# Reordering GpSimd's splits in a first attention stage and moving a top-2 gate's ranking from VectorE to GpSimd

## The chip, the core and the metric

The kernel runs as one program on one core of a Trainium2 chip. Its engines work side by side and meet only at semaphores: TensorE (PE in the profile, its weight loads PEld), VectorE (DVE), ScalarE (ACT), GpSimd (POOL), and the sync engine (SP), which here issues nearly all DMAs. The metric is the device time of one execution in microseconds (us).

## The reference

Three blocks are computed in a row, in float32, for 4 sequences of 576 tokens and width 512:

```python
# 1. causal attention, 8 heads of 64, with a decay bias
cum = np.cumsum(np.maximum(s, 0.0), axis=-1)
bias = -(cum[:, :, :, None] - cum[:, :, None, :])
scores = np.where(causal, -1e9, scale * (q @ k.T) + np.minimum(bias, 0.0))
x = softmax(scores) @ v
# 2. token mixing and a hidden layer of 2048
u = x + (x.T @ U @ V).T
x = u + np.maximum(u @ w_ch1, 0.0) @ w_ch2
# 3. four attention experts of width 64, the best two of four per token
logits = x @ w_gate
topk = np.argpartition(-logits, 2, axis=-1)[..., :2]
w = exp(sel - sel.max()); w /= w.sum() + 1e-9       # sel: the two logits chosen
for e in range(4):
    ye = softmax(causal(scale * (x @ wq[e]) @ (x @ wk[e]).T)) @ (x @ wv[e]) @ wo[e]
    out += (weight of e among the two chosen, else 0) * ye
```

## The kernel before

All products keep nearly full float32 precision: an operand is split into a rounded high part and the low remainder, and three matmuls (high by high, high by low, low by high) replace one. So every tile that TensorE multiplies needs a copy (high part) and a subtraction (low part) ahead of it, and these are what ScalarE, VectorE and GpSimd mostly do.

**Stage one (phase A)** is the first attention. A step of the loop (`body_a`, lines 1508 and following for VectorE) handles two pairs of heads, `u` = 0 and 1; there are 16 pairs. In a pair each of its two heads has five score tiles ("S", u, h, i), in the order of `ORDER`. Per tile TensorE makes the scores, VectorE adds the bias and takes the row minimum (`dve_min`, L1392), ScalarE takes the exponential (`act_exp`, L1118), TensorE transposes two tiles later (L817), ScalarE and VectorE write the transposed tile's high and low parts (L1131, L1403), and TensorE multiplies with V one head later (L843). Between the score tiles TensorE also transposes q and k of the next pair: six units ("N", u, "K" or "Q", part), L908 and L913. These read `cut`, a single buffer of the high and low parts of q and k, which GpSimd writes (`cut_qk`, L636 and L638) once all six units of the pair before have been transposed. GpSimd also splits V of the next pair (`split_v` L625, then L686), once the pair before last has finished its products with V, and scales finished rows (`scale_rows`, L706). The order of these on GpSimd is written out in `values_a`: V, then `cut_pair`, then `scale_rows`.

**Stage two** is the mixing and the hidden layer, from about 320 to 752 us. **Stage three (phase C)** is the expert attention: four steps, one for each sequence ("body" 0 to 3), each with two pairs of experts, so four heads a, b, c, d in this order, of five score tiles each. Their order for TensorE, ScalarE and VectorE is one list, `SEQ_C`. In it stand the projections of k and q (K[1] and Q[1] in head a, K[0] and Q[0] of the next sequence in head d), the values V[0] to V[4] of the next sequence (in c and d, the last just ahead of tile d[2]), the output tiles OUT and the row factors RB. V holds 260 columns: 256 values and the four gate logits. ScalarE copies each V tile into `ve` (L1308). After the last one VectorE runs `gate_ranks` (L1650 to L1664): 13 small operations over 5 x 4 logits a partition, each waiting for the one before by the semaphore `gate_step`. They give the rank of each expert, the mask of the best two, and logits minus the largest. ScalarE takes `gate_exp` after tile a[0], and VectorE makes `gate_weights` (five operations, L1670 to L1674) after tile a[2]. Both stand a head or more ahead of where the weights are used: `dve_invert` in head c. GpSimd splits `ve` into V's parts (`values_c`, L625 and L759) once the last V tile is copied.

K[0] of the next sequence has to pass VectorE (`qk_unit`, L1462 for K, L1459 for Q) before the sync engine can exchange the halves of K through a DMA (KX, L508). The next sequence's first score tile (L797) waits for that DMA and for the last Q[0] unit.

Before the loop of phase C the same things stand in a prologue: V[0] to V[4], K[0] and Q[0] of sequence 0, with `gate_ranks(0)` on VectorE ahead of its K and Q units.

## Time and profile before

| | |
|---|---|
| time, three runs | 1050.11, 1050.15 and 1052.22 us, median 1050.15 |
| the profiled execution | 1050.81 us, its span 1048.0 us |
| busy, share of the span | PE 89%, PEld 75%, DVE 49%, ACT 46%, POOL 16% |
| phase A | from the start to about 320 us |
| stage two | 320 to 752 us, PE busy 300.0 of 300 us in its middle |
| phase C | 752 us to the end, PE busy 81 to 87% in its stretches of 50 us from 800 to 1000 us |
| chain that ended last, whole span | PE 72%, DVE 8%, issue 7%, POOL 6%, ACT 2%, DMA 2% |
| largest line of another engine in the chain | POOL cut L638 3% |

The share of busy time is a mean over three stages. What a change in one stage is worth has to be read in that stage. Spans on POOL are rough, and the ends of matmuls are modelled.

### The profile page before, as it was taken

How to read it: one execution, taken by the hardware profiler on the slowest of the kernel's cores; microseconds unless marked ns; L12 is line 12 of the kernel's file. 1: busy time of each engine (PE TensorE's matmuls, PEld its weight loads, DVE VectorE, ACT ScalarE, POOL GpSimd, SP SyncE). 2: the span in 40 equal slices, each digit the busy share in tenths (PEclk: the TensorE clock that was granted, in tenths of full speed). 3: DMA queues.
4: the chain of work that ended last, by engine and by line, in shares of the span. 5: the costliest groups of instructions: out<-in, count | busy, mean ns of one | idle time of the engine just before them, and what ended most of it. 6: DMA issues, size and time to landing. Idle time of an engine off the chain costs nothing.

```text
span 1048.0 us, 17035 instructions
## 1 busy us (share of the span) xinstructions
PE 937.5 (89%) x5372; PEld 782.4 (75%) x5372; DVE 518.2 (49%) x1362; ACT 478.7 (46%) x1206; POOL 167.1 (16%) x157
## 2 busy tenths in 40 slices
PE   7899898989967899999999999999879779779785
PEld 4777676767755688888888888889877768768674
DVE  4777777777755743321131131122356664756662
ACT  3777777777754433211111011111336565556572
POOL 4434435253412000000000000000112020020000
PEclk8999999999997999999999999999988989889898
DMA  8545454444300133300000000000000001011111
GB/s 197 137 101 122 113 124 113 106 114 100 87 12 21 52 110 101 81 1 0 1 1 1 1 1 1 1 1 1 1 24 23 24 24 46 23 33 35 46 46 45
DMA packets 90532, 54.10 MB, mean 52 GB/s; under 512 B 67280, under 2 KB 75472, under 8 KB 90480
## 3 DMA queue, kind: packets, MB, share of 16 engines
q1 hardware_dynamic: 89280, 53.13, 19.7%
q8 instruction: 31, 0.51, 0.2%
q10 hardware_dynamic: 1200, 0.30, 0.1%
q14 instruction: 21, 0.17, 0.1%
HBM read 34.46 MB, written 4.79 MB: 37 GB/s over the span
## 4 chain that ended last, share of the span: by engine, by line
PE 72%; DVE 8%; issue 7%; POOL 6%; ACT 2%; DMA 2%; SPq 1%; POOLq 0%; DVEq 0%; ACTq 0%
PE slot L773 9%; PE slot L774 9%; PE slot L775 9%; PE ptp L773 6%; PE ptp L774 6%; PE ptp L775 6%; PE ptp L817 6%; PE O L843 5%; PE slot L797 4%; POOL cut L638 3%; PE slot L798 3%; PE slot L908 2%; DMA KX<-QK 2%; PE slot L872 2%; POOL cut L636 1%
## 5 line engine op out<-in xcount | busy, mean ns | idle before, releaser
L1118 ACT ACTIVATE Pb<-biased,row_min 64x576 f32<-64x576 f32 (+4 forms) x240 | 144.9, 604 | 132.0 <-DVE row_min L1392 129.7
L1278 ACT ACTIVATE hhi<-ptp 128x512 fp32r<-128x512 f32 (+1 forms) x80 | 44.4, 555 | 324.4 <-PE ptp L775 324.4
L1592 DVE SCALAR_TENSOR_TENSOR hlo<-ptp,hhi 128x512 fp32r<-128x512 f32 (+1 forms) x80 | 51.0, 638 | 282.6 <-ACT hhi L1278 282.6
L817 PE MATMUL ptp<-identf,Pb 128*128 128x128 f32 (+1 forms) x720 | 117.0, 272 | 30.3 <-issue 29.0
L797 PE MATMUL slot<-QK 128*128 128x288 f32 (+4 forms) x288 | 105.6, 371 | 24.2 <-DMA KX<-QK 19.1
L1403 DVE TENSOR_TENSOR PTlo<-ptp,PThi 128x320 fp32r<-128x320 f32 (+4 forms) x240 | 116.6, 487 | 16.4 <-ACT PThi L1131 11.5
L1392 DVE CUSTOM_DVE_ANT_0 biased<-slot,ncum 64x576 f32<-64x576 f32 (+4 forms) x160 | 86.6, 541 | 70.8 <-PE slot L801 60.5
L773 PE MATMUL slot<-hhi,w2hi 128*128 128x512 f32 (+1 forms) x320 | 117.8, 368 | 0.3 <-DVE hlo L1592 0.3
L775 PE MATMUL ptp<-uhi,w1lo 128*128 128x512 f32 (+1 forms) x320 | 117.7, 368 | 0.0
L773 PE MATMUL ptp<-uhi,w1hi 128*128 128x512 f32 (+1 forms) x320 | 117.7, 368 | 0.0
L775 PE MATMUL slot<-hhi,w2lo 128*128 128x512 f32 (+1 forms) x320 | 117.7, 368 | 0.0
L774 PE MATMUL ptp<-ulo,w1hi 128*128 128x512 f32 (+1 forms) x320 | 117.7, 368 | 0.0
L774 PE MATMUL slot<-hlo,w2hi 128*128 128x512 f32 (+1 forms) x320 | 117.7, 368 | 0.0
L817 PEld LDWEIGHTS ptp<-identf,Pb 128*128 128x128 f32 (+1 forms) x720 | 74.6, 145 | 51.5 <-issue 45.4
L1131 ACT ACTIVATE PThi<-ptp 128x320 fp32r<-128x320 f32 (+4 forms) x240 | 102.7, 428 | 3.5 <-PE ptp L817 2.0
L798 PE MATMUL slot<-KX,QK 128*128 128x288 f32 (+4 forms) x288 | 92.9, 327 | 0.0
L843 PE MATMUL O<-PThi,Vhl 128*128 128x512 f32 (+4 forms) x240 | 90.8, 388 | 0.0
L797 PEld LDWEIGHTS slot<-QK 128*128 128x128 f32 x288 | 57.8, 201 | 34.4 <-issue 15.6
L1392 DVE CUSTOM_DVE_ANT_0 biased<-slot,zmask 64x576 f32<-64x576 f32 (+4 forms) x80 | 43.3, 542 | 67.0 <-PE slot L798 65.1
L843 PE MATMUL O<-PTlo,Vhl 128*128 128x512 f32 (+4 forms) x240 | 75.5, 337 | 0.0
L737 POOL MEMSET x2hi<- 128x256 f32 x1 | 0.3, 312 | 431.8 <-PE slot L775 431.8
L773 PEld LDWEIGHTS slot<-hhi,w2hi 128*128 128x128 f32 x320 | 60.4, 189 | 10.4 <-DVE hlo L1592 0.5
(165 smaller groups left out, 1855.8 us busy)
## 6 DMA issues: line engine op xcount, KB each, us to landing
KX<-QK SPq DMA_DIRECT2D x48, 288.0 KB, 3.9
ncum<-neg_cum SPq DMA_DIRECT2D x32, 288.0 KB, 4.6
qkn<-in_q SPq DMA_DIRECT2D x32, 128.0 KB, 2.9
vn<-in_v SPq DMA_DIRECT2D x32, 128.0 KB, 3.7
w1raw<-in_moe_w_ch SPq DMA_DIRECT2D x16, 256.0 KB, 2.8
w2raw<-in_moe_w_ch SPq DMA_DIRECT2D x16, 256.0 KB, 3.1
out<-osb SPq DMA_DIRECT2D x16, 256.0 KB, 2.0
qkn<-in_k SPq DMA_DIRECT2D x30, 128.0 KB, 2.5
```

Of the source, the lines that this page charges most:

```text
L773: pe.matmul(out_ap, a[0], b[0], start=first, stop=False)
L774: pe.matmul(out_ap, a[0], b[1], start=False, stop=False)
L775: return pe.matmul(out_ap, a[1], b[0], start=False, stop=last)
L797: pe.matmul(dst, QK[u][:, h, qs], QK[u][:, 2 + h, ks], start=True, stop=False)
L798: last = pe.matmul(dst, QK[u][:, h, qs], KX[u][:, h, ks], start=False, stop=not masked)
L817: last = pe.transpose(ptp[n % 2][:, j * w:(j + 1) * w], Pb[i][0:w, j * P:(j + 1) * P], identf[0:w, 0:w])
L843: last = pe.matmul(out_, Vhl[u][:, j, h, :], p[h][:, j * KSTEP + lo:j * KSTEP + S], start=j == 0 and p is PThi, stop=j == NT - 1 and p is ...
L1118: act.activation(Pb[i][0:w, 0:n], biased[0:w, m % 2, 0:n], ACT.Exp, bias=row_min[0:w, m % 10:m % 10 + 1], scale=-1.0, accum_out=row_sum[u] ...
L1131: last = act.activation(pt_tile(PThi[h], i, w), ptp[n % 2][:, 0:(i + 1) * w].rearrange("p (j w) -> p j w", w=w), ACT.Copy)
L1392: dve.tensor_tensor_reduce(out=shape(biased[0:w, m % 2, 0:n]), in0=src, in1=shape(bias_of(w, i, n)), scale=1.0, scalar=BIG, op0=ALU.add, o ...
L1403: last = dve.tensor_tensor(pt_tile(PTlo[h], i, w), ptp[n % 2][:, 0:(i + 1) * w].rearrange("p (j w) -> p j w", w=w), pt_tile(PThi[h], i, w) ...
L1592: dve.scalar_tensor_tensor(out=hlo[f % 2][:, 0:n], in0=hidden_bank(c, f), scalar=0.0, in1=hhi[f % 2][:, 0:n], op0=ALU.max, op1=ALU.subtrac ...
```

## The change

In phase A `cut_pair` now stands ahead of the V split for every pair, and no longer only for the very first. `scale_rows` stays last.

In phase C `gate_ranks` moves from VectorE to GpSimd, ahead of the V split in `values_c`. Instead of comparing two tensors, GpSimd subtracts them and then compares with zero. It forms the largest logit as a sum over the expert of rank 0. So 13 operations become 19, of which 18 are followed by a wait for themselves on the new semaphore `rank_step`. The constant `rank0` (four memsets) is set by GpSimd too. `gate_exp` moves from tile a[0] to b[0] and `gate_weights` from a[2] to b[2].

```diff
             def values_a(d, kind):
                 for u in range(2):
                     pair = at(u, 2, d)
-                    if kind == "first" and u == 0:
+
+                    if kind != "last" or u == 0:
                         cut_pair(kind, u, d)
                     pool.wait_ge(v_in[u], at(48, 48, d))
                     dst = split_v(pool, phA, u, pair, vn[u][:, :, :, :], kind == "first")
@@
                     if kind == "first" and u == 0:
                         select_rows(0)
-                    elif kind != "last" or u == 0:
-                        cut_pair(kind, u, d)
@@
+            def gate_ranks(batch):
+
+                steps = 18
+                step = [0]
+                x = ve[:, :, NQ:NV]
+                top, rank, largest = g1[:, 0, :].unsqueeze(2), gw[:, 2], gw[:, 0]
+
+                def chain(ins):
+                    step[0] += 1
+                    ins.then_inc(rank_step, 1)
+                    pool.wait_ge(rank_step, at(step[0], steps, batch))
+                    hold(pool)
+
+                chain(pool.tensor_copy(rank, rank0[:, :, :]))
+                for n in range(1, E):
+                    wins = ge[:, :, 0:E - n]
+                    chain(pool.tensor_tensor(wins, x[:, :, 0:E - n], x[:, :, n:E], ALU.subtract))
+                    chain(pool.tensor_single_scalar(wins, wins, 0.0, ALU.is_ge))
+                    chain(pool.tensor_tensor(rank[:, :, n:E], rank[:, :, n:E], wins, ALU.add))
+                    chain(pool.tensor_tensor(rank[:, :, 0:E - n], rank[:, :, 0:E - n], wins, ALU.subtract))
+
+                chain(pool.tensor_single_scalar(largest, rank, 0.5, ALU.is_lt))
+                chain(pool.tensor_tensor(largest, largest, x, ALU.mult))
+                chain(pool.tensor_tensor(largest[:, :, 0:2], largest[:, :, 0:2], largest[:, :, 2:4], ALU.add))
+                chain(pool.tensor_tensor(top, largest[:, :, 0:1], largest[:, :, 1:2], ALU.add))
+                chain(pool.tensor_single_scalar(gw[:, 3], rank, 1.5, ALU.is_lt))
+                assert step[0] == steps
+                pool.tensor_tensor(gw[:, 0], x, top.to_broadcast([P, NT, E]), ALU.subtract).then_inc(gate_in, 1)
+
@@
             def values_c(d, kind):
                 wait_values(pool, kind, d)
+                if kind != "first":
+
+                    pool.wait_ge(gate_step, at(0, 5, d))
+                hold(pool)
+                gate_ranks(d)
@@
-                        if x[1:] == (0, 0, 0):
+                        if x[1:] == (0, 1, 0):
                             gate_exp(d)
@@
-            gate_ranks(0, "first")
@@
-                        if (u, h, i) == (0, 0, 2):
+                        if (u, h, i) == (0, 1, 2):
                             gate_weights(d)
@@
-                    elif x_ == V[-1]:
-                        gate_ranks(d + 1, "middle")
```

GpSimd in the loop of phase A, the half with `u` = 0, before (Vhl is the split V, cut the split q and k, xT the scaled rows; ISA and REGISTER_ALU are waits and counts):

```order
L620 ISA
L625 CAST Vhl_59<-vn_81 128x5x2x64
L685 REGISTER_ALU
L686 TENSOR_TENSOR Vhl_59<-vn_81,Vhl_59 128x5x128
L631 ISA
L632 ISA
L636 CAST cut<-qkn_79 128x20x64
L637 REGISTER_ALU
L638 TENSOR_TENSOR cut<-qkn_79,cut 128x20x64
```

The same place now:

```order
L633 ISA
L637 CAST cut<-qkn_79 128x20x64
L638 ISA
L639 TENSOR_TENSOR cut<-qkn_79,cut 128x20x64
L685 ISA
L621 ISA
L626 CAST Vhl_59<-vn_81 128x5x2x64
L687 REGISTER_ALU
L688 TENSOR_TENSOR Vhl_59<-vn_81,Vhl_59 128x5x128
```

The two instructions of `cut` moved past the two of V, and with them their wait for the transposes.

VectorE in head d of phase C before, from the middle of the ranking to the first K unit (gw, ge and g are the gate's small tiles; the L1392 rows are tile d[2]):

```order
L1660 TENSOR_TENSOR gw<-gw,ge 128x5
L1661 TENSOR_TENSOR gw<-gw,ge 128x5
L1663 TENSOR_SCALAR gw<-gw 128x20
L1664 TENSOR_TENSOR gw<-ve,g_125 128x20
L1392 ISA biased,row_min<-slot,zmask 128x256
L1392 ISA row_min 128x1
L1403 TENSOR_TENSOR PTlo_53<-ptp,PThi_51 128x3x128
L1421 TENSOR_TENSOR summed_61<-O,low_part 64x512
L1454 TENSOR_TENSOR y<-summed_61,norm 128x576
L1462 TENSOR_TENSOR QK_55<-slot,QK_55 64x288 x2
```

The same place now, from the end of tile d[1] (the same instructions stand 39 lines further down in the file):

```order
L1431 ISA row_min 128x1
L1442 TENSOR_TENSOR PTlo_53<-ptp,PThi_51 128x128
L1431 ISA biased,row_min<-slot,zmask 128x256
L1431 ISA row_min 128x1
L1442 TENSOR_TENSOR PTlo_53<-ptp,PThi_51 128x3x128
L1460 TENSOR_TENSOR summed_61<-O,low_part 64x512
L1493 TENSOR_TENSOR y<-summed_61,norm 128x576
L1501 TENSOR_TENSOR QK_55<-slot,QK_55 64x288 x2
```

All 13 gate operations between tiles d[1] and d[2] are gone, and with them the wait for the last `ve` copy.

GpSimd in the prologue of phase C before:

```order
L748 MEMSET yhi_130 128x64
L749 MEMSET ylo_131 128x64
L625 CAST Vhl_59<-ve 128x5x2x64
L759 TENSOR_TENSOR Vhl_59<-ve,Vhl_59 128x5x128
L765 TENSOR_TENSOR x2lo<-xT,x2hi 128x576 x3
```

And now, from the last steps of the ranking on:

```order
L773 TENSOR_SCALAR gw<-gw 128x20
L774 TENSOR_TENSOR gw<-gw,ve 128x20
L775 TENSOR_TENSOR gw<-gw 128x5x2
L776 TENSOR_TENSOR g_125<-gw 128x5
L777 TENSOR_SCALAR gw<-gw 128x20
L779 TENSOR_TENSOR gw<-ve,g_125 128x20
L626 CAST Vhl_59<-ve 128x5x2x64
L798 TENSOR_TENSOR Vhl_59<-ve,Vhl_59 128x5x128
L804 TENSOR_TENSOR x2lo<-xT,x2hi 128x576 x3
```

The V split now stands behind all 19 operations of the ranking, in the prologue as in the loop.

## Rows read from the trace of the kernel before

**Rows 1.** Busy time in a window of phase A: PE, PEld, DVE, ACT, POOL.

```profile
63.34:246.44 183.10, 164.20 (x1152) 130.13 (x1150) 136.43 (x412) 141.12 (x391) 77.75 (x51) 1.00 0.47 113
```

**Rows 2.** Waits from 20 to 320 us: total us, times, longest.

```profile
PE slot L908 <- POOL cut L638: 11.5, 12, 1.1
...
PE slot L908 <- issue: 1.0, 1, 1.0
```

**Rows 3.** Timeline of POOL, one pair of phase A: start, us, what.

```profile
173.19 0.72 POOL L625 CAST Vhl<-vn 128x640 fp32r<-128x640 f32 x1 [10.39 <-PE O L843]
173.99 1.55 POOL L686 TENSOR_TENSOR Vhl<-vn,Vhl 128x640 fp32r<-128x640 f32 x1
175.48 1.26 POOL L636 CAST cut<-qkn 128x1280 fp32r<-128x1280 f32 x1
176.82 2.94 POOL L638 TENSOR_TENSOR cut<-qkn,cut 128x1280 fp32r<-128x1280 f32 x1
179.71 1.42 POOL L706 TENSOR_TENSOR xT<-summed,norm 128x576 f32 x1
```

**Rows 4.** Timeline of PE, the same pair.

```profile
172.95 0.33 PE L913 MATMUL slot<-identf,cut 64*128 64x64 f32 x2
...
179.90 0.63 PE L908 MATMUL slot<-identf,cut 128*128 128x128 f32 x4 [1.09 <-POOL cut L638]
...
192.47 0.30 PE L827 MATMUL ptp<-PThi,Vhl 128*128 128x64 f32 x1
```

**Rows 5.** Timeline of DVE, the same pair.

```profile
182.17 0.16 DVE L1432 TENSOR_SCALAR row_sum<-row_sum 128x10 f32<-128x10 f32 x1
```

**Rows 6.** Timeline of DVE, prologue of phase C.

```profile
767.70 0.18 DVE L1656 TENSOR_REDUCE g<-ve 128x5 f32<-128x20 f32 x1 [4.80 <-ACT ve L1308]
...
772.16 1.88 DVE L1462 TENSOR_TENSOR QK<-slot,QK 64x288 fp32r<-64x288 f32 x4
```

**Rows 7.** Timeline of ACT, prologue of phase C.

```profile
770.46 0.82 ACT L1315 ACTIVATE QK<-slot 64x288 fp32r<-64x288 f32 x2 [0.75 <-PE slot L775]
```

**Rows 8.** Timeline of DVE, head d of body 0.

```profile
820.42 0.18 DVE L1656 TENSOR_REDUCE g<-ve 128x5 f32<-128x20 f32 x1 [1.56 <-ACT ve L1308]
...
821.65 1.44 DVE L1661 TENSOR_TENSOR gw<-gw,ge 128x15 f32<-128x15 f32 x1
...
824.57 0.18 DVE L1664 TENSOR_TENSOR gw<-ve,g 128x20 f32<-128x20 f32 x1
...
829.02 0.93 DVE L1462 TENSOR_TENSOR QK<-slot,QK 64x288 fp32r<-64x288 f32 x2
...
833.31 0.93 DVE L1459 SCALAR_TENSOR_TENSOR QK<-slot,QK 64x288 fp32r<-64x288 f32 x2
```

**Rows 9.** Timeline of POOL, head d of body 0.

```profile
821.46 1.60 POOL L759 TENSOR_TENSOR Vhl<-ve,Vhl 128x640 fp32r<-128x640 f32 x1
```

**Rows 10.** Timeline of PE in phase C.

```profile
796.56 0.42 PE L827 MATMUL ptp<-PThi,Vhl 128*128 128x64 f32 x1
...
824.10 0.22 PE L797 MATMUL slot<-QK 128*128 128x128 f32 x1
...
834.73 0.61 PE L797 MATMUL slot<-QK 128*128 128x288 f32 x1 [3.47 <-DMA KX<-QK]
...
856.55 0.30 PE L827 MATMUL ptp<-PThi,Vhl 128*128 128x64 f32 x1
```

**Rows 11.** Small POOL work, groups by line: busy us, mean ns, idle before.

```profile
L646 POOL MEMSET row_sum<- 128x10 f32 x4 | 0.4, 108 | 0.0
...
L727 POOL TENSOR_TENSOR U3lo<-Un,U3hi 128x128 fp32r<-128x128 f32 (+1 forms) x6 | 1.9, 348 | 0.1
```

**Rows 12.** Timeline of POOL at the start: an operation that waits for its forerunner.

```profile
1.19 0.29 POOL L666 TENSOR_SCALAR_AFFINE_SELECT identf<-identf 128x128 f32<-128x128 f32 x1 [0.24 <-POOL identf L664]
```

**Rows 13.** Timeline of ACT, head a of body 1.

```profile
844.50 0.82 ACT L1315 ACTIVATE QK<-slot 64x288 fp32r<-64x288 f32 x2 [0.36 <-PE slot L775]
```

**Rows 14.** Timeline of DVE, head b of body 1.

```profile
861.75 2.00 DVE L1620 TENSOR_TENSOR x2lo<-xT,x2hi 128x576 fp32r<-128x576 f32 x1 [1.31 <-ACT x2hi L1291]
```

More of the change, by code:

```diff
@@ L369, in attention_moe_experts_kernel @@
         gate_step, gate_in, gate_exped = sem("gate_step"), sem("gate_in"), sem("gate_exped")
+        rank_step = sem("rank_step")
         y_hi, y_lo = sem("y_hi"), sem("y_lo")
@@ L750, in _ @@
             last.then_inc(c_consts, 1)
+            def gate_ranks(batch):
[22 more added lines that the diff above has]
+                pool.tensor_tensor(gw[:, 0], x, top.to_broadcast([P, NT, E]), ALU.subtract).then_inc(gate_in, 1)
+            for e_ in range(E):
+                last = pool.memset(rank0[:, :, e_], float(E - 1 - e_))
+            last.then_inc(c_consts, 1)
+            pool.wait_ge(c_consts, 9)
             def values_c(d, kind):
                 wait_values(pool, kind, d)
+                if kind != "first":
+                    pool.wait_ge(gate_step, at(0, 5, d))
+                hold(pool)
+                gate_ranks(d)
                 for u in range(2):
@@ L1631, in _ @@
                 weight_low(DT + n + 1, lo_[:, :, :], raw[:, :, :], hi_[:, :, :])
-            GATE = 17
-            x = ve[:, :, NQ:NV]
-            top, total = g1[:, 0, :], g1[:, 1, :]
+            GATE = 5
+            total = g1[:, 1, :]
             def wide(a):
@@ L1648, in chain_of, with gate_weights @@
                 return chain
-            def gate_ranks(batch, kind):
-                wait_values(dve, kind, batch)
+            def gate_weights(batch):
                 chain = chain_of(batch, 0)
-                rank = gw[:, 2]
-                chain(dve.tensor_reduce(top, x, AX.X, ALU.max))
-                chain(dve.tensor_copy(rank, rank0[:, :, :]))
-                for n in range(1, E):
-                    chain(dve.tensor_tensor(ge[:, :, 0:E - n], x[:, :, 0:E - n], x[:, :, n:E], ALU.is_ge))
-                    chain(dve.tensor_tensor(rank[:, :, n:E], rank[:, :, n:E], ge[:, :, 0:E - n], ALU.add))
-                    chain(dve.tensor_tensor(rank[:, :, 0:E - n], rank[:, :, 0:E - n], ge[:, :, 0:E - n],
-                                            ALU.subtract))
-                chain(dve.tensor_single_scalar(gw[:, 3], rank, 1.5, ALU.is_lt))
-                dve.tensor_tensor(gw[:, 0], x, wide(top), ALU.subtract).then_inc(gate_in, 1)
-            def gate_weights(batch):
-                chain = chain_of(batch, 12)
                 dve.wait_ge(gate_exped, at(1, 1, batch))
@@ L1678, in y_low @@
                 dve.tensor_tensor(ylo[u][:, 0:S], y[:, :], yhi[u][:, 0:S], ALU.subtract).then_inc(y_lo, 1)
-            for e_ in range(E):
-                dve.memset(rank0[:, :, e_], float(E - 1 - e_))
-            gate_ranks(0, "first")
             for x_, c in phC.plan["prologue"][NT:]:
```

## The prediction

> **What bounds the kernel now.** I read the page's chain of waits first: outside TensorE it runs through GpSimd's `cut` in phase A and through VectorE in phase C. So the stages are looked at one by one. The second stage (320 to 752 us) is solid TensorE and is not touched.
>
> Phase A repeats every 18.31 us, once a pair: the window of 183.10 us in [rows 1] is ten periods. In it TensorE is busy 16.4 us a pair, ScalarE 14.1, VectorE 13.6, GpSimd 7.8. So no engine is full, and yet the period is steady: something goes round in a circle. The table of waits shows what: twelve times TensorE's transposes of q and k (L908) wait for `cut` (L638), 11.5 us in all, and once more, 1.0 us, under "issue" [rows 2]. The timeline of GpSimd shows why. The transposes that still read the old `cut` end at 172.95 + 0.33 = 173.28 [rows 4], but GpSimd is then busy with V from 173.19 to 175.54, and only at 175.48 does it begin `cut`, done at 179.76 [rows 3]. TensorE had reached L908 at 179.90 - 1.09 = 178.81 [rows 4].
>
> Phase C is bound elsewhere. In the prologue VectorE stands in the gate's ranking from 767.70 to 772.16, and then makes the low parts of the two K units in 1.88 us, before the exchange of K can start [rows 6]. In head d it ranks from 820.42 to 824.75 [rows 8], and at the end of that head TensorE waits 3.47 us for the exchanged K [rows 10]. One ranking operation took 1.44 us there, others 0.18: it lies across GpSimd's V split, 821.46 to 823.06, and ends with it [rows 8, 9]. The GPSIMD Engine Reference of the Trainium skill (Specifications) says that GpSimd shares its SBUF interfaces with VectorE, and that VectorE instructions with two SBUF inputs contend for them; the trace agrees, 1.44 against 0.18 us.
>
> **Phase A, the cut ahead of V.** The same instructions run, only their order changes. `cut` can begin when the last transpose is reported, about 173.45, and takes 179.76 - 175.48 = 4.28 us: done at 177.73, 1.1 us before TensorE wants it. So the wait goes entirely, in all twelve pairs and the thirteenth under "issue": 12.5 us. GpSimd's wait for the transposes now has the V split queued behind it. V is then split from 177.73 to 180.08 instead of by 175.54; its reader is L827 at 192.47 [rows 4], 12 us later, and its other waiter, the next load of V, comes a period later. The loads of q and k are issued a period ahead and only move earlier. Covered, so nothing.
>
> What is late next? GpSimd's scaling (1.42 us, [rows 3]) would run from 180.1 to 181.5. VectorE's `row_sum` operation, at 182.17 now [rows 5], moves up with TensorE by 1.09 to 181.08 and so comes to lie across it by 0.4 us. TensorE's next transposes depend on it. If it is held as the ranking was, 0.4 us of each pair is lost, if not nothing: 0 to 5.0 us for twelve pairs. A one-input operation under GpSimd does not appear in phase A's rows, so I take the middle, 2.4. Phase A: 12.5 - 2.4 = 10.1 us, with bounds of 7.5 and 12.5.
>
> **Phase C, prologue.** Without the ranking the K units follow ScalarE's high parts, the second of which is done at 770.46 + 0.82 = 771.28 [rows 7]. One unit is half of the first 1.88, 0.94 us, so both are done at 772.2 and not at 772.16 + 1.88 = 774.04. Gain 1.8 us; between 1.5 and 2.0.
>
> **Phase C, head d, three times.** With no ranking, tile d[2] is handled at about 820.3 and ScalarE's exponential, now held behind it, follows. TensorE has projected both K units when it comes to tile d[3], 824.10 [rows 10]. ScalarE needs 0.82 us a unit [rows 7] and is done by 825.0. VectorE and ScalarE then owe a transposed tile and a small sum, which I estimate at 1.4 us, so VectorE's second K unit starts at 826.4 and not at 829.02 [rows 8]: 2.6 us earlier, and the exchanged K lands 2.6 earlier, near 832.1. But the last Q unit, 833.31 to 834.24 now [rows 8], was hidden 0.5 us behind that landing. TensorE's two Q units, ScalarE's copies, tile d[4] and the low part of y stand ahead of it, and by the same replay it starts at 831.5, done at 832.45. So the Q unit becomes the bound, the first score tile starts at 832.5 and not at 834.73 [rows 10], and the gain is 2.2 us. Bounds: 3.5, the whole wait; 0.6, if the V split, now later, lies across the low part of y and delays it by its own 1.60 us [rows 9]. Three times 2.2 is 6.6.
>
> **Phase C, the ranking on GpSimd.** The trace has no such small operation chained on GpSimd. The nearest rows are a memset of 10 columns at 0.108 us and a two-input operation of 128 at 0.348 [rows 11]; a step that waits for its forerunner stood 0.24 us idle ahead of it [rows 12]. So a step is 0.19 to 0.6 us; I take 0.4, and 19 steps are 7.6 us (3.6 to 11.4). GpSimd was idle in these places. The V split (2.4 us) comes after it, at 820.4 + 7.6 = 828.0. Its first reader is L827 at 856.55, for the prologue's ranking, begun at 767.7, at 796.56 [rows 10]. The exponential of the gate, moved to b[0], comes at the same time. Hidden in full, so cost zero; if the cover were gone it would be paid 1:1. The Trainium skill's GPSIMD Engine Reference (Engine selection) would keep such elementwise work on VectorE, as GpSimd is about twice as slow with two inputs; by it the 13 operations of 0.18 us would be some 5 us in all, still hidden, so the rule does not decide here: what counts is that VectorE's time is on the path and GpSimd's is not.
>
> **Phase C, the gate weights.** Five operations of about 0.2 us, 1.05 us, move from a[2] to b[2], in four bodies. In head a they were hidden: the K unit behind them needs ScalarE's high part, which ends at 844.50 + 0.82 = 845.32 [rows 13], and VectorE is there at 845.30. So nothing is gained. At b[2] they stand ahead of the sum and of y, on which ScalarE's next copies and the low part of x2 (L1620) depend. In bodies 1 and 2 that low part is itself held by a V split for 2.00 us [rows 14], which swallows most of the delay. 0 to 1.05 a body, I take 0.4: 1.6 us lost.
>
> **The sum.** Phase A 10.1, prologue 1.8, heads d 6.6, gate weights -1.6: 16.9 us. Against the profiled execution, 1050.81, that is 1033.9. Its own time is 0.66 above the median of the runs, 1050.15, so I forecast 1033.3 us.
>
> **Rivals.** (a) The circle of phase A closes again through other engines. For it: TensorE is at 16.4 of 18.31 us, and ScalarE and VectorE work in step with it, so the freed 1.0 us may come back as many short waits. Against it: VectorE and ScalarE sit idle over 4 us a pair. If two thirds of the gain go, phase A gives 3.5 and the time is 1050.2 - 10.3 = 1040.
>
> (b) GpSimd's later V split and its 19 steps contend with VectorE. For it: the 1.44 us row. Against: most of VectorE's work there reads PSUM. Heads d then give 0.6 each and the weights cost 1.05 each: 10.1 + 1.8 + 1.8 - 4.2 = 9.5, the time 1040.7.
>
> (c) Slower: GpSimd's small steps cost far more than the rows suggest. The prologue leaves 796.56 - 1.8 - 767.7 - 2.4 = 24.7 us for 19 steps, each later body 856.55 - 2.2 - 820.4 - 2.4 = 31.5. From 1.3 us a step TensorE waits for V in body 0, from 1.66 in all. The lateness is 4 x 19 x step - 24.7 - 94.5 and passes the 16.9 us gained at 1.79 us a step. At 2.0 it is 32.8 and the time 1066. Against: the upper bound from the rows is 0.6.
>
> (d) More than counted: no collision with `row_sum` and the full 3.5 in each head d: 12.5 + 1.8 + 10.5 = 24.8, the time 1025.
>
> **Chances.** Forecast 0.66 (its own range 1028 to 1038), (a) 0.13, (b) 0.10, (c) 0.04, (d) 0.05; the remaining 0.02 is no change, if another circle of the same length stood behind both waits. What can be told from no change here is 0.2%, 2 us. So faster 0.94, same 0.02, slower 0.04. The range for 8 in 10 takes the forecast and most of (a) and (b): 1027 to 1042.
>
> **What would show it.** In the profile after: L908's wait for `cut` gone and the period of phase A at 17.2 to 17.5 us; `cut` done before TensorE comes, V's split right behind it; `row_sum` longer than 0.16 us if the collision is real. In phase C: VectorE's K units in the prologue some 1.8 us earlier; the wait of L797 for KX shorter by 1 us, or put down to the Q unit L1459's successor; the ranking on GpSimd 4 to 11 us long and no L827 waiting for it. I am wrong if the period stays at 18 us, if L827 waits for V, or if steps on GpSimd take over 1 us.

## The result, and the profile after

| | median of the runs | profiled execution | its span | granted clock |
|---|---|---|---|---|
| before | 1050.4 us (1050.11 to 1052.22) | 1050.81 us | 1048.0 us | 0.953 |
| after | 1035.22 us (1034.62 to 1035.72) | 1034.62 us | 1032.7 us | 0.952 |

The ratio is 0.9852, with an interval of 0.9835 to 0.9869: 1.5% faster, or 15.5 us. 1033.3 was forecast. The total came out close. The terms did not: the first stage gave more than I counted, the ranking perhaps, and the gate weights cost about six times what I counted. The experiments show that.

First the picture of phase A. GpSimd's timeline in two pairs (start us, us, engine and line, output<-input, in brackets the idle time ahead and what ended it), to be held against [rows 3]:

```profile
114.00 1.25 POOL L637 CAST cut<-qkn 128x1280 fp32r<-128x1280 f32 x1 [9.27 <-PE slot L952]
115.34 2.93 POOL L639 TENSOR_TENSOR cut<-qkn,cut 128x1280 fp32r<-128x1280 f32 x1
118.21 0.72 POOL L626 CAST Vhl<-vn 128x640 fp32r<-128x640 f32 x1
119.01 1.56 POOL L688 TENSOR_TENSOR Vhl<-vn,Vhl 128x640 fp32r<-128x640 f32 x1
120.52 1.42 POOL L706 TENSOR_TENSOR xT<-summed,norm 128x576 f32 x1
131.39 1.25 POOL L637 CAST cut<-qkn 128x1280 fp32r<-128x1280 f32 x1 [9.45 <-PE slot L952]
...
136.40 1.56 POOL L688 TENSOR_TENSOR Vhl<-vn,Vhl 128x640 fp32r<-128x640 f32 x1
137.92 1.42 POOL L706 TENSOR_TENSOR xT<-summed,norm 128x576 f32 x1
...
766.12 0.22 POOL L779 TENSOR_TENSOR gw<-ve,g 128x20 f32<-128x20 f32 x1 [0.18 <-POOL gw L777]
766.29 0.72 POOL L626 CAST Vhl<-ve 128x640 fp32r<-128x640 f32 x1
```

`cut` starts as soon as the last transpose is reported, is done at 118.27, and the V split follows. It starts again 17.39 us later; over ten pairs (from 62.13 to 235.19) the mean is 17.31, against 18.31 before [rows 1]. The last two rows are the end of the ranking in the prologue of phase C.

TensorE's waits from 20 to 310 us (engine, line waited for: us in total, times, longest), to be held against [rows 2]:

```profile
PE ptp L856 <- issue: 12.5, 38, 0.8
PE ptp L901 <- DVE inv L1475: 6.0, 14, 1.9
```

Single rows of it, from TensorE's timeline:

```profile
119.35 0.60 PE L947 MATMUL slot<-identf,cut 128*128 128x128 f32 x4
...
122.53 0.33 PE L901 MATMUL ptp<-identf,inv 128*128 128x128 f32 x1 [0.24 <-DVE inv L1475]
...
139.75 0.33 PE L901 MATMUL ptp<-identf,inv 128*128 128x128 f32 x1 [0.37 <-DVE inv L1475]
...
768.03 0.58 PE L836 MATMUL slot<-QK 128*128 128x288 f32 x1 [3.50 <-DMA KX<-QK]
```

No wait for `cut` is left: TensorE comes for it at 119.35. One for `inv` has come up: 0.24 and 0.37 us in turn. Of the 14 times in the table one, of 1.9 us, stands in the kernel before as well; the other thirteen are new and come to 4.1 us.

Phase C has to be read with TensorE's busy time and idle time apart, since the granted clock differs. In these views of a stretch the columns are: length, then busy time of TensorE, its weight loads, VectorE, ScalarE and GpSimd, the granted clock, DMA share and GB/s. Of the kernel before, the third stage:

```profile
752.70:1048.00 295.30, 238.70 (x1424) 209.41 (x1424) 173.97 (x486) 166.21 (x427) 36.02 (x42) 0.87 0.11 33
```

Of the kernel after, the second and third stages:

```profile
299.85:743.08 443.23, 430.79 (x2092) 362.95 (x2092) 121.13 (x213) 84.20 (x153) 7.66 (x17) 0.98 0.08 22
743.08:1032.70 289.62, 237.06 (x1424) 208.29 (x1424) 160.41 (x430) 165.70 (x427) 54.71 (x122) 0.88 0.11 33
```

TensorE's idle time in the third stage is 295.30 - 238.70 = 56.6 us before and 52.6 after. The first stage gained 313.00 - 299.85 = 13.15 us (start of its last scaling), the third 5.7, and the second lost 3.5, though the change touches nothing there.

### The profile page after: what moved, and what is told of

It is laid out like the page before. It is cut to its first block, busy times and chain, and to the rows that moved or that the text cites. A ratio compares the mean times of both kernels' runs of the same rounds, so it can differ in the third digit from the quotient of the medians.

```text
span 1032.7 us, 17147 instructions
## 1 busy us (share of the span) xinstructions
PE 938.0 (91%) x5372; PEld 787.4 (76%) x5372; DVE 505.8 (49%) x1306; ACT 475.6 (46%) x1206; POOL 185.9 (18%) x237
## 4 chain that ended last, share of the span: by engine, by line
PE 81%; issue 6%; DVE 6%; ACT 4%; DMA 1%; POOL 1%; DVEq 0%; SPq 0%; ACTq 0%; POOLq 0%
PE slot L812 10%; PE slot L813 10%; PE slot L814 10%; PE ptp L856 8%; PE ptp L812 7%; PE ptp L813 7%; PE ptp L814 7%; PE O L882 6%; PE slot L836 5%; PE slot L837 4%; PE slot L947 2%; PE slot L911 2%; DMA KX<-QK 1%; PE ptp L866 1%; PE slot L840 1%
## 5 line engine op out<-in xcount | busy, mean ns | idle before, releaser
L813 PEld LDWEIGHTS ptp<-ulo,w1hi 128*128 128x128 f32 x320 | 60.6, 189 | 10.1
```

The costliest lines, as they stand in the source:

```text
L813: pe.matmul(out_ap, a[0], b[1], start=False, stop=False)
```

## The second stage: a stretch at half clock that comes and goes

In both kernels TensorE stands idle for 1.84 us at the same place, waiting for VectorE. What follows differs. The granted clock behind that idle time, before:

```profile
352.00:356.00 4.00, 2.46 (x10) 1.67 (x10) 3.48 (x7) 0.00 (x0) 0.00 (x0) 1.00 0.01 2
356.00:360.00 4.00, 4.00 (x20) 3.33 (x20) 1.95 (x5) 2.21 (x5) 0.00 (x0) 1.00 0.02 4
```

and after:

```profile
339.00:343.00 4.00, 2.16 (x6) 1.67 (x6) 3.13 (x6) 0.04 (x1) 0.00 (x0) 0.76 0.01 2
343.00:347.00 4.00, 4.00 (x11) 2.71 (x10) 1.82 (x5) 0.80 (x2) 0.00 (x0) 0.50 0.00 0
347.00:351.00 4.00, 4.00 (x17) 3.27 (x17) 1.57 (x4) 2.03 (x5) 0.00 (x0) 0.89 0.01 4
```

TensorE went through 20 matmuls in 4 us in the one case and 11 in the other: it was at 1.2 and not at 2.4 GHz. My first theory was that the earlier arrival had brought this about.

I filled the idle time with seven unused matmuls, in the kernel after and in the one before:

```diff
+if b == B - 1 and n == 2:
+    for _ in range(7):
+        pe.matmul(banks[0], U3hi[:, 0, :], xnhi[b % 2][:, 0, :], start=True, stop=True)
 mixed((b - 1) * 2 * DT + n)
```

In the kernel after:

> The changed kernel, with seven more matmuls of 128x512 (results unused) ahead of the mixed unit at which TensorE stood idle for 1.84 us in the second stage. Theory: the clock granted after that idle stays at 1.00, the 3.3 us come back, the third stage begins near 739.9 instead of 743.2: 1035.2 - 3.3 = 1031.9 us. Rival (the second stage is slower for another reason, such as a transfer or VectorE's work falling elsewhere): no change, 1035.2 us, or up to 0.5 us slower if the seven run past VectorE's release.

In the kernel before:

> The kernel before, with the same seven matmuls at the same place. There the granted clock stayed at 1.00 after the idle. Theory: nothing to be had, 1050.4 us within 0.3. Rival (the seven matmuls help for another reason than the clock): about 1047 us as in the changed kernel.

And the changed kernel ran once more, unaltered, beside others:

> The changed kernel itself, beside the kernel before and three variants on one chip. Theory: its waits are the same in every execution, and what differs is at what moments TensorE's granted clock falls; so the time spreads over some 3 us, and in the trace the idle time of TensorE in the third stage is 50.4 to 52.6 us while its busy time lies anywhere between 237 and 243. Median 1035 us, up to 1038 if the clock falls in both stages. Rival (the first trace was typical, the clock falls at the same places each time): second stage 443.2, third 289.6 us again.

Measured: with the fill 1034.85 us (1034.41 to 1036.19; ratio to before 0.9846, 0.982 to 0.9872), so nothing won. Filling the kernel before gave 1049.94, ratio 0.9984 (0.997 to 0.9999), too little to tell. The repeat gave 1034.9 (0.9846, 0.9809 to 0.9883), with this profile of its second and third stages:

```profile
299.25:739.00 439.75, 427.33 (x2092) 360.44 (x2092) 121.05 (x213) 84.15 (x153) 7.64 (x17) 0.99 0.07 22
739.00:1032.90 293.90, 243.44 (x1424) 213.71 (x1424) 160.41 (x430) 165.53 (x427) 54.59 (x122) 0.85 0.11 33
```

It is the same kernel, and its second stage is as long as before (439.7). So the 3.5 us are no fixed cost of the change. But the total is the same, because here the third stage took 293.9 us and not 289.6: TensorE was idle 50.5 us, 2 less than in the first profile, but busy for 243.4 instead of 237.1. When the clock falls is a matter of moments, and what one stage saves another can lose. Of the twelve profiles without the seven matmuls three had the full stretch at half clock in the second stage, and a fourth a shorter one (clock 0.68 over 4 us, stage 440.6 us). Two of these four are variants whose first two stages are those of the kernel before; so the earlier arrival is not what brings it. The two profiles with the seven matmuls did not have it, which two profiles cannot show to be more than luck. My theory for the fill was wrong in its sum: its second stage took 439.5 us as hoped, and its third 293.7.

## The parts one by one

**The cut ahead of V, alone.** The kernel before, with `cut_pair` ahead of the V split:

```diff
-if kind == "first" and u == 0:
+if kind != "last" or u == 0:
     cut_pair(kind, u, d)
...
-elif kind != "last" or u == 0:
-    cut_pair(kind, u, d)
```

> Only the first stage is changed: GpSimd makes the parts of q and k ahead of V's; the third stage ranks on VectorE as before. Theory: the parts add up and the changed kernel's second stage lost time because TensorE's granted clock fell after the idle of 1.84 us at the mixed units; since the first stage then ends at the same moment as in the changed kernel, the first stage gains 13.2 us (last scaling near 299.9 instead of 313.0) and the second loses 3.5 again, so 1050.4 - 13.2 + 3.5 = 1040.7 us, and the third stage is 295.2 us long as before. Rival 1 (the loss in the second stage has nothing to do with the first): 1037.2 us. Rival 2 (my predicted term: first stage 10.1, second untouched): 1040.3 us, told apart from the theory by where the last scaling stands (302.9 against 299.9).

Measured: 1037.27 us (1036.0 to 1040.51), ratio 0.9873 (0.9841 to 0.9904), so 13.3 us. The last scaling starts at 299.33, the second stage takes 439.4. The theory was right on the first stage, and wrong that the clock must fall in the second.

**The third stage's part, alone** (ranking and weights). The changed kernel, with `cut_pair` behind the V split again:

```diff
-if kind != "last" or u == 0:
+if kind == "first" and u == 0:
     cut_pair(kind, u, d)
...
+elif kind != "last" or u == 0:
+    cut_pair(kind, u, d)
```

> Only the third stage is changed: ranking on GpSimd and the gate weights a head later; the first stage is as before. Theory: first and second stages as before (third begins at 752.8), third shorter by 5.7 us as in the changed kernel: 1050.4 - 5.7 = 1044.7 us. Rival (the predicted terms 1.8 + 6.6 - 1.6 hold, and something of the shifted first stage ate the rest): 1043.6 us. If the clock of the second stage fell here too it would be 1048.

Measured: 1048.14 us (1044.26 to 1052.86 in ten runs), ratio 0.9968 (0.995 to 0.9986): 3.4 us only. The profile is of its longest run, 1052.86: second stage 444.4, third 293.2, TensorE idle 50.4 and busy 242.8 there. Behind the idle 1.84 us of its second stage the clock was 0.50 from 356 to 360 us, with first and second stages as in the kernel before. The ten runs lie wide apart and go with their mean clock, from 1044.26 us at 0.955 to 1052.86 at 0.941. So 6.2 us of waits had gone, about as expected, and 4.1 us of busy time (242.8 against 238.7) had been added in that profile; the clock had taken much of the gain. What in this part makes it do so?

**The weights back in head a.** The changed kernel, with this edit:

```diff
-if x[1:] == (0, 1, 0):
+if x[1:] == (0, 0, 0):
     gate_exp(d)
...
-if (u, h, i) == (0, 1, 2):
+if (u, h, i) == (0, 0, 2):
     gate_weights(d)
```

> The changed kernel, with the gate's exponential and weights back in head a (tiles 0 and 2), the ranking still on GpSimd, which ends some 5 us before head a begins. Theory: in head b the five operations cost TensorE 1.2, 0.4, 0.5 and up to 2.7 us in the four bodies, 4.8 us in all and not the 1.6 I had counted; back in head a they are hidden behind ScalarE's high part, so 3.5 to 4.8 us less: 1031 us. Rival 1 (my predicted term): 1.6 less, 1033.6. Rival 2 (they cost as much in head a, since GpSimd's V split now lies there and stretches them): no change, 1035.2.

Measured: 1025.71 us (1022.31 to 1028.52), ratio 0.975 (0.9704 to 0.9795), beside 1034.9 for the changed kernel on the same chip. So this small move of five operations, with ScalarE's exponential that moves along and was not tested apart, costs 9.2 us by the medians, and 5.8 to 12.9 by single runs. Its third stage:

```profile
739.24:1026.60 287.36, 236.88 (x1424) 208.13 (x1424) 159.45 (x430) 165.64 (x427) 54.09 (x122) 0.87 0.12 34
```

Idle is 287.36 - 236.88 = 50.48 us. In the repeat of the changed kernel it was 50.46. So all 6.5 us between the two profiles are busy time: the same 1424 matmuls at a lower clock. The sum of the waits is no dearer with the weights in head b; my theory (4.8 us of waits) was wrong as well, though its sign was right. Behind the equal sums stands an exchange. With the weights in head b the waits of the transposes under "issue" are 15.7 us and not 10.5, among them 1.22, 1.78, 1.73 and 2.64 us behind the five operations in the four bodies. In return the waits for VectorE's low part of x2 are 1.4 us and not 3.9, and three waits of 0.71 us for the second K unit, in head a, are gone.

Two profiles alone do not carry this, since in the first profile of the changed kernel the busy time of the third stage was 237.1 us, hardly more than here. Of the six profiles with ranking on GpSimd, weights in head b and nothing filled in the third stage, four have 242.8 to 244.2 us of busy time there. The other two, 235.2 and 237.1, are among the three that had the full stretch at half clock in the second stage. The two with the weights in head a have 234.7 and 236.9. TensorE's idle time is 49.4 to 53.6 us in the six and 50.5 and 51.4 in the two. The granted clock of whole executions says it more firmly: with `cut` ahead of V it is 0.944 to 0.953 in all 20 runs with the weights in head b, and 0.955 to 0.963 in the four with them in head a, whose times (1022.31 to 1028.52 us) lie all below the others (1031.6 to 1037.58).

How a wait turns into clock is seen in the first body. TensorE of the changed kernel (the repeat):

```profile
785.36 0.52 PE L837 MATMUL slot<-KX,QK 128*128 128x384 f32 x1
787.11 0.66 PE L856 MATMUL ptp<-identf,Pb 128*128 128x128 f32 x2 [1.22 <-issue]
```

Its stretches of 4 us behind that (columns as above):

```profile
787.00:791.00 4.00, 3.78 (x15) 3.23 (x16) 1.84 (x5) 1.89 (x5) 0.55 (x1) 0.50 0.00 0
791.00:795.00 4.00, 4.00 (x24) 3.94 (x24) 1.10 (x3) 1.70 (x5) 0.00 (x0) 0.71 0.00 0
...
803.00:807.00 4.00, 4.00 (x20) 3.95 (x20) 1.09 (x3) 1.79 (x4) 0.00 (x0) 0.57 0.01 2
```

And with the weights in head a, the same place (0.24 us later on the clock of the trace):

```profile
785.51 0.52 PE L837 MATMUL slot<-KX,QK 128*128 128x384 f32 x1
785.84 0.63 PE L856 MATMUL ptp<-identf,Pb 128*128 128x128 f32 x2
```

and the stretches behind it:

```profile
787.24:791.24 4.00, 4.00 (x33) 3.94 (x32) 1.63 (x4) 2.40 (x7) 0.88 (x1) 1.00 0.00 0
791.24:795.24 4.00, 3.90 (x33) 3.48 (x32) 2.47 (x11) 2.66 (x8) 0.00 (x0) 1.00 0.01 2
...
803.24:807.24 4.00, 4.00 (x34) 3.79 (x33) 2.34 (x8) 2.78 (x7) 1.05 (x4) 1.00 0.01 2
```

Both come into this place at half clock, from waits that both have. Without a further wait the clock is back at 1.00 by 787; with the 1.22 us it stays at 0.50 until 793, and it falls once more from 804 to 807, behind a wait of 1.15 us that both kernels have. With the weights in head a it is 1.00 all the way from 787.24 to 811.24, over that wait too. In 4 us TensorE does 15 matmuls here and 33 there. The Trainium skill's page "TensorE: Matmul & The Clock Gate" (HAM oscillation — how this bites in real kernels) tells of waits between blocks of matmuls after which each block starts slow again. The rows show something near to it: here the clock was low already, and behind the further wait it was 0.50 and 0.71 where it was 1.00 and 1.00 without it. This is one place, in the first body; the others were not followed in this way.

The wait itself came from VectorE. Its five gate operations in head b of the repeat, and behind them the next score tile and the low part of a transposed tile:

```profile
783.12 0.74 DVE L1692 TENSOR_TENSOR gw<-gw 128x20 f32<-128x20 f32 x1
783.89 0.17 DVE L1693 TENSOR_REDUCE g<-gw 128x5 f32<-128x20 f32 x1
784.10 1.19 DVE L1694 TENSOR_SCALAR g<-g 128x5 f32<-128x5 f32 x1
785.33 0.19 DVE L1695 RECIPROCAL g<-g 128x5 f32<-128x5 f32 x1
785.55 0.41 DVE L1696 TENSOR_TENSOR gate_w<-gw,g 128x20 f32<-128x20 f32 x1
786.18 0.29 DVE L1431 CUSTOM_DVE_ANT_0 biased<-slot,zmask 128x128 f32<-128x128 f32 x1 [0.22 <-DVE gate_w L1696]
...
786.40 0.48 DVE L1442 TENSOR_TENSOR PTlo<-ptp,PThi 128x320 fp32r<-128x320 f32 x1
```

That low part is read from the buffer into which the two transposes at 787.11 write, so they wait until it is done, at 786.88; with the weights in head a it was done at 784.90. What GpSimd does meanwhile:

```profile
780.97 4.29 POOL L804 TENSOR_TENSOR x2lo<-xT,x2hi 128x576 fp32r<-128x576 f32 x3 [16.91 <-ACT x2hi L1330]
785.21 0.72 POOL L626 CAST Vhl<-ve 128x640 fp32r<-128x640 f32 x1
```

The five take 785.96 - 783.12 = 2.84 us; in the other three bodies 1.68, 1.69 and 1.78, where only the first of them is long (0.83, 0.83 and 0.94 us). In head a, in the other kernel, the same five take 1.02:

```profile
771.63 0.17 DVE L1692 TENSOR_TENSOR gw<-gw 128x20 f32<-128x20 f32 x1
...
772.05 0.17 DVE L1694 TENSOR_SCALAR g<-g 128x5 f32<-128x5 f32 x1
...
772.47 0.18 DVE L1696 TENSOR_TENSOR gate_w<-gw,g 128x20 f32<-128x20 f32 x1
```

The ends tell why. The 1.19 us operation ends at 785.29, and GpSimd's three x2lo operations end at 785.26; the 0.41 one ends at 785.96, and GpSimd's cast at 785.93. The first of the five, 0.74 us instead of 0.17, ends at 783.86, about where the second of the three x2lo operations ends. Each was held until GpSimd's instruction was over. The reduction and the reciprocal were not. The Trainium skill's page "SBUF — State Buffer" (SBUF: two separate sides) has the ports that the two engines share as a lock that one instruction holds to its end, and wanted on VectorE by operations with two SBUF inputs or in a two-port mode. The trace agrees with the lock: 1.19 us instead of 0.17, for a TENSOR_SCALAR of five columns. What the hold adds to the cost of the new place was not tested apart from the place itself.

**The ranking alone, weights in head a, first stage as before.** The edit is the last two put together.

> Only the ranking is changed: it is on GpSimd as in the changed kernel, while the gate's exponential and weights stay in head a and the first stage is as before. Theory: ranking on GpSimd shortens TensorE's idle time in the third stage from 56.6 to 50.5 us and, with no weights in head b to lengthen a low stretch, its busy time does not rise: the third stage is 287 to 290 us instead of 295.3, the time 1042 to 1044 us. By my predicted terms, 1.8 + 6.6 = 8.4, it would be 1042.0. Rival (the gain of ranking on GpSimd needs the earlier first stage, since the clock falls at other moments): 1047 us or more, with busy time above 241 in the third stage.

Measured: 1038.81 us (1035.77 to 1045.16), ratio 0.9875 (0.982 to 0.993), 13.1 us, or 7 to 19 by the interval. Its third stage:

```profile
753.74:1039.90 286.16, 234.72 (x1424) 207.50 (x1424) 159.55 (x430) 165.33 (x427) 53.97 (x122) 0.88 0.12 34
```

Idle fell by 5.2 us (51.4 against 56.6), and busy time by 4.0 (234.7 against 238.7). That fewer waits also brought a better clock is likely but not shown: with the weights in head a busy time is 238.6 to 240.3 us in the three profiles with ranking on VectorE and 234.7 and 236.9 in the two with it on GpSimd, while one and the same kernel has spread from 237.1 to 243.4.

**The weights alone.** The kernel before, with ScalarE's exponential and the five operations moved to head b and nothing else:

```diff
-if x[1:] == (0, 0, 0):
+if x[1:] == (0, 1, 0):
     gate_exp(d)
...
-if (u, h, i) == (0, 0, 2):
+if (u, h, i) == (0, 1, 2):
     gate_weights(d)
```

> The kernel before, with the gate's exponential and weights moved from head a (tiles 0 and 2) to head b, and nothing else: the ranking stays on VectorE, the first stage as it was. Theory: moving them costs little in waits (some 1.2 to 2.7 us in head b of each body, of which 1.3 us twice and 0.7 us three times come back at the low part of x2 and at the second Q unit), but the wait in head b of the first body lies in a stretch at half clock and lengthens it; so TensorE's idle time in the third stage stays near 56.6 us and its busy time rises from 239 by 3 to 6: 1054 to 1056 us. Rival 1 (my predicted term): 1.6 us more, 1052. Rival 2 (only together with the ranking on GpSimd does it cost): 1050.4 us.

Measured: 1058.43 us (1055.31 to 1060.46), ratio 1.0057 (1.0041 to 1.0073), 6.0 us slower. In its third stage of 300.5 us TensorE is idle 58.0 and busy 242.5: in this one profile 1.4 of the loss are waits and 3.8 busy time. The five operations take 2.84 us in the first body here too. The move costs by itself, as the theory had it. Beside the ranking on GpSimd the medians put it at 9 us, but by the intervals of the ratios (an estimate) that is 4 to 16, so that it costs more there is not shown.

By ratios the parts fit: cut 0.9873 and the third stage's part 0.9968 make 0.9841, where the whole change gave 0.9852 and 0.9846. The third stage's part is the ranking's 0.9875, worsened by the weights to 0.9968.

## Two tests of the contention

**V split ahead of the ranking.** The changed kernel, with `gate_ranks(d)` behind the first V split:

```diff
-gate_ranks(d)
 for u in range(2):
     ...
     pool.tensor_tensor(dst[1], src, dst[0], ALU.subtract).then_inc(phC.v_split, 1)
+    if u == 0:
+        gate_ranks(d)
```

> The changed kernel, with GpSimd splitting V of heads a and b ahead of its ranking and no longer behind it. Theory: the low part of y, 1.37 us under the V split, is back at 0.75; the V split lies under VectorE's row minima, which read PSUM, and stretches nothing; TensorE's wait for the last Q unit in head d is shorter by 0.6 us in the first body and 0.3 in the second: 0.9 us less, 1034.3 us, seen in the waits rather than in the time. The ranking ends 2.4 us later and nobody waits for it. Rival: the ranking's steps are what stretches VectorE, not the V split; then the low part of y stays above 1 us and head d is unchanged, 1035.2 us.

Measured: 1035.08 us (1031.82 to 1036.7), ratio 0.9844 (0.9802 to 0.9887): no difference. VectorE in head d:

```profile
812.02 1.68 DVE L1494 TENSOR_TENSOR y<-summed,norm 128x576 f32<-128x576 f32 x1
...
820.53 0.75 DVE L1701 TENSOR_TENSOR ylo<-y,yhi 128x576 fp32r<-128x576 f32 x1
```

The low part of y is back at 0.75 us (1.37 with the ranking first), so it was the V split that held it and not the ranking's small steps. But I had overlooked `y` itself, which has two SBUF inputs too and is now the one that is held, 1.68 us instead of 0.76. The collision only changed its victim.

**The scaling ahead of V in phase A.** The changed kernel, with the block of `scale_rows` ahead of the V split and not behind it:

```diff
 cut_pair(kind, u, d)
+if exists(d, u - 2):
+    ...
+    scale_rows(at(u - 2, 2, d), u, ...)
 pool.wait_ge(v_in[u], at(48, 48, d))
 ...
-if exists(d, u - 2):
-    ...
-    scale_rows(at(u - 2, 2, d), u, ...)
```

> The changed kernel, with GpSimd's scaling of the first stage ahead of the V split, so the V split and not the scaling lies across VectorE's row_sum operation. Theory: an operation of VectorE with one input is slowed to about twice its time while GpSimd runs (0.32 against 0.16 us), whatever runs on GpSimd; row_sum is 0.32 in more pairs than in the changed kernel, and TensorE's wait on inv grows by up to 0.16 us a pair: 1035.2 to 1037 us. Rival (as I had predicted: the operation is held until GpSimd's one ends): row_sum reaches 1 us or more and the time rises by 5 us or more. If the scaling has to wait for its inputs there, V comes late instead and the period grows for that reason, which the waits will show.

Measured: 1034.95 us (1031.6 to 1037.58), ratio 0.9847 (0.9802 to 0.9892), no difference. The `row_sum` operations, in turn:

```profile
122.25 0.17 DVE L1471 TENSOR_SCALAR row_sum<-row_sum 128x10 f32<-128x10 f32 x1
139.32 0.31 DVE L1471 TENSOR_SCALAR row_sum<-row_sum 128x10 f32<-128x10 f32 x1
```

I had expected "slowed to twice its time". The ends speak for a hold instead: this one ends at 139.63 and the V split on GpSimd at 139.60. In the changed kernel it runs from 139.04 to 139.36, and GpSimd's scaling ends at 139.34 (137.92 + 1.42). Of that instruction 0.30 us were left when `row_sum` came, and `row_sum` took 0.16 us longer for it. In the other pairs it starts after GpSimd's end and takes 0.16.

## Keeping TensorE busy in the idle stretches

The last edit puts unused matmuls into the third stage's idle time:

```diff
+for _ in range(9):
+    pe.matmul(O[:, 0, :], x2hi[:, 0, 0:P], x2hi[:, 0, 0:512], start=True, stop=True)
 for x, c in phC.plan["prologue"]:
...
+if i == 0 and h == 0 and u == 0 and ph is phC:
+    wait_slot_free(pe, ph, c, d)
+    for _ in range(12 if kind == "first" else 8):
+        pe.matmul(slot_of(c)[:, c.bank % 2, 0:512], wqh[:, 0, 0:P], ..., start=True, stop=True)
```

With the weights in head a:

> The changed kernel with the weights back in head a, and with unused matmuls of 128x512 in TensorE's idle time: nine at the start of the third stage (idle 3.2 us), twelve ahead of the first scores of the first body (idle 3.5 us) and eight ahead of those of the other bodies (idle 3.1 to 3.6 us). Theory: what the third stage still loses is the clock that falls after these idle stretches (0.66 in its first 10 us, 0.68 and 0.66 later); kept busy, the clock stays higher and TensorE's busy time for the same work falls by 5 us or more: 1019 to 1022 us. Rival 1: the clock falls later instead, and nothing is won, 1025.7. Rival 2: the matmuls run on past the wait's end, at half clock above all, and cost up to 5 us: 1030.

With the weights left in head b:

> The changed kernel, the weights left in head b, with the same unused matmuls as above. Theory: if low clock is what the move of the weights costs, part of it comes back when the idle stretches ahead of it are filled, as above: 1026 to 1031 us. Rival (the cost is the wait itself, or GpSimd's work beside VectorE's): 1035 us, and the waits of the trace are those of the changed kernel.

Measured: 1023.81 us (1023.14 to 1025.83), ratio 0.9732 (0.9708 to 0.9757), and 1029.44 us (1026.05 to 1032.76), ratio 0.979 (0.9755 to 0.9825). The third stage of the first of them:

```profile
739.85:1021.20 281.35, 239.51 (x1469) 210.09 (x1469) 159.76 (x430) 165.43 (x427) 54.21 (x122) 0.91 0.12 34
```

The stage is 6.0 us shorter than without the fill, the clock 0.91 instead of 0.87. The 45 added matmuls are in the busy time, so the work proper takes less than 239.5. With the weights left in head b, the fill won 5.5 us by the medians (1034.9 to 1029.4), though it makes no unit of the work ready any sooner. But the intervals of the two ratios (0.9755 to 0.9825, and 0.9809 to 0.9883 for the changed kernel) touch, so even this gain is likely and not shown. It fits the clock as the price of the weights, but is no proof, since the fill also helps in stretches that have nothing to do with them. Between the weights in head a without the fill (0.975) and with it (0.9732) the intervals overlap as well, so that the fill adds to it is not shown. These two are the fastest kernels of this study, and both are clear of the changed kernel.

## Why the prediction was right in the total and wrong in its terms

- **Phase A, the cut ahead of V: forecast 10.1 us (7.5 to 12.5), measured 13.3.** The mechanism is as described: the wait is gone, `cut` is done at 118.27 and TensorE comes for it at 119.35, the 1.1 us that I worked out, V comes right behind, and the period fell by 1.00 us to 17.31, inside the 17.2 to 17.5 I gave. The size was off, above the upper bound: in every profile with `cut` ahead of V the last scaling starts at 299.3 to 300.3 us, and in the others at 313.0 or later. The terms missed on both sides. The collision with `row_sum` was put at 2.4 us. GpSimd's scaling does hold that operation, but for 0.16 us and in every other pair, some 1 us in all (an estimate: 0.13 us more of waiting in seven pairs). Yet TensorE waits for `inv` in every pair, 0.24 us also where nothing is held, and 4.1 us in all: this loss was larger than the term, and mostly of another cause. It was outweighed by what I had put at nothing. The short idle times put down to "issue" fell from 15.0 [rows 2] to 12.5 us, and from 20 us on TensorE's busy time for the same 1810 matmuls fell from 258.46 to 256.43. So 12.5 + 2.5 - 4.1 + 2.0 = 12.9 of the 13.0 us gained in that stretch are accounted for; why busy time fell stays open.
- **Prologue of phase C: forecast 1.8, measured 1.8.** The wait for the exchanged K was 5.32 us before and is 3.50 now, at 768.03.
- **Heads d: forecast 6.6 us, measured 5.1 in waits.** With the weights in head a, where nothing else blurs it, the idle time ahead of head d's transposes (1.33, 1.49 and 1.61 us) is gone, and the wait before the first scores is 3.57, 3.30 and 3.06 us where it was 3.47, 3.53 and 3.60. That is 1.2, 1.7 and 2.2 us. The Q unit is the bound in two of three bodies, as worked out. I wrote that the wait would be shorter by 1 us or be put down to the Q unit; it is the latter, and it is as long as before, since TensorE now gets there sooner. With the prologue that makes 6.9 us, while the idle time of the stage fell by 6.1 (56.6 to 50.5): in the last body 0.9 us came back as new short waits, 1.70 where it was 0.80.
- **What the waits of phase C brought besides: nothing counted, 4.0 us measured** as shorter busy time, in the one profile with the ranking alone, where one kernel's profiles lie up to 6.3 us apart. The two terms together, 8.4 forecast, came to 13.1 by the ratio; its interval, 7 to 19 us, holds the forecast too.
- **Ranking on GpSimd, hidden: right.** A step takes 0.20 to 0.27 us and is followed by 0.18 to 0.21 idle: 0.40, as taken. The ranking lasts 7.6 us in the prologue (7.6 forecast), and 7.9 to 8.5 in the bodies, where a step can be held by VectorE (0.79 us instead of 0.22, beside `y`). No transfer or matmul waits for V.
- **Gate weights in head b: forecast 1.6 us, measured 9.2.** This is the step that failed, and in three ways. The five operations were priced at 1.05 us, but there GpSimd's x2lo and V split hold them, and they take 2.84 in the first body and 1.7 to 1.8 in the others. I held that nothing was gained in head a, but the three waits of 0.71 us for the K unit there are gone. And I priced the delay as a wait, at 0.4 us a body, swallowed for the most part by x2's low part. The waits do cancel: TensorE's idle time does not grow (50.46 and 50.48 us). What grows is its busy time, by 6.6 us between these two profiles. In the first body, where it was followed, that is because the wait lies where the clock is low already and keeps it there.
- **The total.** By the ratios, 13.3 + 13.1 - 9.9 (the weights: 0.9968 against 0.9875 is 0.94%) = 16.5 us, where the whole gave 15.5; the forecast was 10.1 + 8.4 - 1.6 = 16.9. The errors, 3.2 and 4.7 us too little gained and 8.3 us too little lost, nearly cancelled. That the total came within 2 us of the forecast is luck; by the intervals each of the last two is uncertain by some 6 us.
- **The rivals.** Of (a), that the circle closes elsewhere, the waits for `inv` are a part, 4.1 us, outweighed by other gains. Of (b), contention, the mechanism is real: it makes the five weight operations longer, and y's low part by 0.6 and 0.3 us in the first two bodies. How much of the time it costs was not told apart. (c) did not occur: the steps stayed at 0.4 us. (d) was right about phase A alone.

Left open: whether the weights cost more beside the ranking on GpSimd (9 us by the medians) than without it (6), what the hold has to do with it, and at which moments a wait brings the clock down. Runs of one kernel lie some 9 us apart at most with the same instructions.

## What to carry to other kernels

Read a stage's TensorE time as idle and busy apart, before and after: a move that leaves the sum of the waits unchanged can still cost several us by the clock, and in the place followed here the wait was dear because it stood just behind others, where the clock was low already. Ahead of moving small VectorE operations, look at what GpSimd runs at the new place, and compare the ends of the two. And run the parts of a combined change one by one even if the total comes out as forecast: here one of three parts gave back 9 us.

## What was not expected of the hardware

- The same idle time of 1.84 us was followed by full clock in one execution and by half clock for some 6 us in another, of the same kernel too.
- With identical instructions, TensorE's busy time for the 1424 matmuls of the third stage was 237.1 and 243.4 us in two profiles of the changed kernel.
- VectorE's one-input TENSOR_SCALAR on 5 or 10 columns is held until GpSimd's running instruction ends (1.19 us instead of 0.17), while a TENSOR_REDUCE and a RECIPROCAL of the same size in between are not (0.17 and 0.19).
- The hold works both ways: a ranking step of GpSimd, from 813.24 to 814.03, took 0.79 us instead of 0.22 while VectorE made `y` from 813.20 to 813.96.
